# Wide filler products in the limits' search of a two-layer MoE kernel, odd rows loaded to 128 partitions, and closings dealt over tiles

### What is the reference?

```python
X = np.fft.fft(np.fft.fft(x, axis=1), axis=2).real
# first mixture
order = np.argsort(-(x @ w_gate).flatten())
for idx in order:
    tok, e = int(idx) // E, int(idx) % E
    if assigned[tok] >= 0 or counts[e] >= cap:
        continue
    assigned[tok] = e
    counts[e] += 1
for e in range(E):
    out[assigned == e] = np.maximum(x[assigned == e] @ w1[e], 0.0) @ w2[e]
# second mixture, on the output of the first
e_idx = argmax(x @ w_gate); gate_w = softmax weight; eom = sigmoid(x @ w_output_gate)
out[mask] = gate_w * eom * (np.maximum(x[mask] @ w1[e], 0.0) @ w2[e])
```

### What does the change do?

Three things. `keep_busy(n)` puts n bfloat16 products of 512 columns on TensorE, into bank 6, which nothing reads then; there are 3 after each of the 16 rounds of the five serial phases, 6 after each of the five closings, and 6 after the prefix product and its gate parts, 84 in all. The loads of odd rows and of their part of the tables go to 128 partitions in place of 112 (the arithmetic still uses 104). In the part of the search that runs beside the expert products, one tile's VectorE work at a closing is dealt out: the naming goes to the next tile, the slots and expert numbers to later ones, and at the list of places one expression goes one tile later; the last `reopen` is left out.

```diff
--- before.py
+++ after.py
@@ -41,7 +41,7 @@
 OR = QUARTER // OC
 PARTS = ((0, 2 * EC), (2 * EC, 2 * EC + 2 * OC))
 LANES = (P, OR)
-LOADED = (P, 112)
+LOADED = (P, P)
 NC = PARTS[1][1]
 PIECE_AT = (0, 2 * EC * KQ, (2 * EC + OC) * KQ, (2 * EC + OC) * KQ + OC * KREST)
 NU = 4 * B + 2
@@ -110,6 +110,7 @@
 FCH = F // P
 
 MIN2 = N // W2
+BUSY_ROUND, BUSY_CLOSE = 3, 6
 SPIN_START, SPIN_LISTS, SPIN_TURN, SPIN_KINDS, SPIN_BRANCH = 24, 12, 2, 9, 4
 HB = 4
 H_BANKS = [2, 3, 4, 7]
@@ -139,6 +140,7 @@
 CLOSE_AT = {n + 2: ph for n, ph in ACCEPT_AT.items()}
 FIRST_COMPARE_AT = {n + 3 + c: (ph + 1, c) for n, ph in ACCEPT_AT.items() if ph + 1 < E - 1 for c in range(3)}
 HOT_LAST_AT = max(CLOSE_AT) + 1
+SLOTS_AT = (min(CLOSE_AT) + 4, max(CLOSE_AT) + 2)
 COUNTED_BEHIND = {group_of(n)[0]: ph for n, ph in NEW_AT.items() if group_of(n)[0] != group_of(n + 1)[0]}
 BATCHES_AT = {PLACES_AT + 4 + b: range(b, b + 1) for b in range(BATCHES)}
 PIECES = [2, 2, 1, 1, 1, 1] + [0] * (TPE - 6)
@@ -1091,18 +1093,28 @@
                 pe.wait_ge(s_tot, n)
                 pe.matmul(to, tri_b[:], tot_b[:], start=True, stop=True).then_inc(done, 1)
 
+            def keep_busy(n):
+
+                for _ in range(n):
+                    pe.matmul(bank[6][:].rearrange("p (b r) -> p b r", r=P), ones_b[:],
+                              ones_b[:, None, :].to_broadcast([P, 4, P]), start=True, stop=True)
+
             for ph in range(SERIAL):
                 for r in range(rounds(ph)):
                     above_count(ph, r)
                     move(ph, r)
                     gate_parts(ph, r)
+                    keep_busy(BUSY_ROUND)
                 new_count(ph, ind8)
                 gate_parts(ph, rounds(ph))
+                keep_busy(BUSY_CLOSE)
 
             prefix(bank[1][:, 0:E], 1, s_pre)
             late_parts = iter(range(sum(sum(v) for v in GATE_PARTS), E * FCH))
             for _ in range(GATES_BEHIND_PREFIX):
                 gate_part(next(late_parts))
+            keep_busy(BUSY_CLOSE)
+
             def scatter(to, batch, b, ring, hot, q, first, last):
 
                 pe.wait_ge(s_lanes if ring == RING else s_slow_lanes, batch + 1)
@@ -2018,23 +2030,28 @@
                         counted_new(link, ph)
                     subtract(link)
                     shut(link, open_log)
-                    reopen(link)
+                    if ph + 1 < E - 1:
+                        reopen(link)
+                if n - 1 in CLOSE_AT:
                     name(link, open_log)
+                if n in SLOTS_AT:
                     slots(link)
-                    expert_of(link, ph)
-                    if G == FINAL_AT:
-                        expert_of(link, E - 1)
+                if n == PLACES_AT - 3:
+                    expert_of(link, SERIAL)
                 if n == HOT_LAST_AT:
                     link(dve.tensor_scalar(new_b[:, 0:NT1], taken[:, 0:NT1], 0.0, None, ALU.is_gt))
                     dve.tensor_tensor(hot8[:], hot8[:], each_e(new_b), ALU.mult).then_inc(s_new, 1)
                 if n in FIRST_COMPARE_AT:
                     ph, c = FIRST_COMPARE_AT[n]
                     compare(ph, 0, c, c + 1)
-                if n == PLACES_AT:
+                if n == PLACES_AT + 1:
+                    for slot in range(E - 2, E):
+                        expert_of(link, slot)
                     dve.tensor_scalar(surs[:, E:2 * E], alone[:], 1.0, None, ALU.not_equal)
                     link(dve.tensor_tensor(surs[:, 0:E], cnt[:], left[:], ALU.subtract))
                     link(dve.tensor_reduce(move[:], surs, AX.X, ALU.max))
                     dve.tensor_scalar(flag[:], move[:], 0.0, None, ALU.is_gt).then_inc(s_flag, 1)
+                if n == PLACES_AT:
                     dve.wait_ge(s_given, E)
                     link(dve.tensor_tensor(A, A, hot8[:].rearrange("p j e -> p e j"), ALU.add))
                     running(link)
```

### Where does the old version spend its time?

How to read it: one execution, slowest core, us unless ns; L and a number is a source line. 1 busy time by engine, 2 the same in 40 slices (tenths; PEclk the granted TensorE clock), 3 DMA queues, 4 the chain that set the end, 5 groups by cost and what they waited for, 6 DMA issues and landing times.

```text
span 1309.7 us, 30048 instructions
## 1 busy us (share of the span) xinstructions
PE 1242.3 (95%) x10052; PEld 1162.7 (89%) x10053; DVE 734.2 (56%) x2028; ACT 334.8 (26%) x830; POOL 511.9 (39%) x531
## 2 busy tenths in 40 slices
PE   7996888899898999999999989999999999999996
PEld 4785888689797888899989889999999999999995
DVE  5977888775767766754544537334333443344332
ACT  0043010232232333333333322222222222222221
POOL 0000023354646565556565634313542343445411
PEclk8997555699999999999999999999999999999998
DMA  9947232132222213131322122211322121322110
GB/s 293 270 139 250 74 122 66 29 117 73 70 69 73 65 48 98 42 104 53 101 77 77 64 83 75 76 44 36 107 80 76 48 96 46 106 76 69 48 44 18
DMA packets 64105, 114.69 MB, mean 88 GB/s; under 512 B 7737, under 2 KB 47682, under 8 KB 64017
## 3 DMA queue, kind: packets, MB, share of 16 engines
q1 hardware_dynamic: 40512, 71.15, 17.1%
q0 software_dynamic: 11808, 31.03, 7.3%
q10 hardware_dynamic: 11696, 11.36, 3.2%
HBM read 80.36 MB, written 34.45 MB: 88 GB/s over the span
## 4 chain that ended last, share of the span: by engine, by line
PE 80%; DVE 12%; DMA 4%; issue 2%; ACT 1%; SPq 0%; POOL 0%; ACTq 0%; DVEq 0%; POOLq 0%
PE bank L1180 23%; PE bank L1182 23%; PE bank L1181 23%; DMA arena<-in_x_rev 2%; PE bank L1039 2%; PE bank L1056 2%; PE bank L1331 1%; DVE arena L1786 1%; PE bank L986 1%; PE bank L1192 1%; PE bank L1111 1%; DMA spectrum<-arena 1%; PE bank L977 1%; PE bank L1008 1%; DVE hT_low L2079 1%
## 5 line engine op out<-in xcount | busy, mean ns | idle before, releaser
L1180 PE MATMUL bank<-weights_high,hT_high 128*128 (+2 forms) x1328 | 388.8, 293 | 0.1
L1182 PE MATMUL bank<-weights_high,hT_low 128*128 (+2 forms) x1328 | 379.1, 285 | 0.0
L1181 PE MATMUL bank<-weights_low,hT_high 128*128 (+2 forms) x1328 | 378.7, 285 | 0.0
L1180 PE MATMUL bank<-xT_high,weights_high 128*128 128x256 f32 (+2 forms) x1072 | 333.9, 311 | 5.1 <-DVE xT_low L2072 4.4
L1182 PE MATMUL bank<-xT_high,weights_low 128*128 128x256 f32 (+2 forms) x1072 | 330.6, 308 | 0.0
L1181 PE MATMUL bank<-xT_low,weights_high 128*128 128x256 f32 (+2 forms) x1072 | 329.6, 307 | 0.0
L1180 PEld LDWEIGHTS bank<-weights_high,hT_high 128*128 128x128 f32 x1328 | 251.3, 189 | 0.4 <-DVE hT_low L2406 0.3
L1182 PEld LDWEIGHTS bank<-weights_high,hT_low 128*128 128x128 f32 x1328 | 251.1, 189 | 0.0
L1181 PEld LDWEIGHTS bank<-weights_low,hT_high 128*128 128x128 f32 x1328 | 250.6, 189 | 0.0
L1180 PEld LDWEIGHTS bank<-xT_high,weights_high 128*128 128x128 f32 x1072 | 204.0, 190 | 18.8 <-DVE xT_low L2072 5.1
L1182 PEld LDWEIGHTS bank<-xT_high,weights_low 128*128 128x128 f32 x1072 | 203.2, 190 | 11.3
(11 more groups left out here) (282 smaller groups left out, 1399.1 us busy)
## 6 DMA issues: line engine op xcount, KB each, us to landing
arena<-middle ACTq DMA_DIRECT2D x43, 258.0 KB
spectrum<-arena SPq DMA_DIRECT2D x39, 256.0 KB, 3.0
arena<-in_w2a_t SPq DMA_DIRECT2D x8, 1024.0 KB, 5.0
raw<-in_w1a SPq DMA_DIRECT2D x8, 1024.0 KB, 5.2
raw<-in_w2a SPq DMA_DIRECT2D x8, 1024.0 KB, 5.6
raw<-in_w1b SPq DMA_DIRECT2D x8, 1024.0 KB, 5.0
raw<-in_w2b SPq DMA_DIRECT2D x8, 1024.0 KB, 5.6
arena<-in_x SPq DMA_DIRECT2D x4, 768.0 KB, 5.2
```

The lines of the kernel that those rows point to most:

```text
L1180: pe.matmul(out_, a[0], b[0], start=start, stop=False)
L1181: pe.matmul(out_, a[0], b[1], start=False, stop=False)
L1182: return pe.matmul(out_, a[1], b[0], start=False, stop=stop)
```

### What were the times without the change?

| | before |
|---|---|
| time, median of 3 | 1316.09 us (1310.38 to 1317.27) |
| profiled execution | 1311.51 us, span 1309.7 us |
| TensorE busy | 1242.3 us (95%) |
| VectorE busy | 734.2 us (56%) |
| chain that ended last | PE 80%, DVE 12%, DMA 4% |
| mean granted TensorE clock of the core | 0.936 of full |

### Faster or slower?

Run time stayed within half a per cent, up by 0.48%.

The kernel after takes 1319.82 us (median of 10 runs, 1318.37 to 1322.27) against 1314.32 us for the kernel before in the same runs: a ratio of 1.0048, 95% interval 1.0032 to 1.0063. It is slower by half a per cent. The profiled execution has a span of 1316.6 us against 1309.7 and a mean granted clock of 0.942 against 0.936.

A forecast was written before the change was run, and what follows sets the result against it. In the serial search the chain between TensorE and VectorE, neither full, sets the time. Savings of 5 to 7 us (waits), 1 to 2 (lists) and 1 (closings) made 9 us less, 1307 us, 8 in 10 between 1298 and 1325.

The forecast's parts named there:

- the wide products, bursts of six above all, bring the clock back and it then holds: Serial search: 512-column products, bursts of 6 above all, raise TensorE's clock from 1.2 GHz in the first phases; it then holds.
- The value of a full clock: Serial search: a full clock takes 5 to 7 us from VectorE's 13.2 us of waiting for TensorE.
- they fit where TensorE waits: Search rounds: wide products, 0.21 us each, 0.64 us a round, fit into TensorE's 10.1 us of waiting for comparisons.
- The way out that was named: Search: clock stays at 1.2 GHz, 84 wide products put about 16 us onto the chain, 1332 us; slower by over 0.5%: 0.21.
- The closings were counted at 1 us: Expert products: dealing out closings wins at most the 4.4 us waited for VectorE's x pieces, 3.3 excluded; 1 us counted.
- The loads were priced at nothing: Start of kernel: loads to 128 partitions move about 1 MB more, priced at nothing, 1.5 us either way.

### Why was the prediction wrong?

The forecast was 1307 us, 9 us less; the kernel takes 5.5 us more, which is still inside the range of 1298 to 1325 us. The main cause of the slowdown is the 84 wide products in the search. Put into the kernel before by themselves they cost 20 us (ratio 1.0151), and taken out of the changed kernel they leave it at 1299.5 us, 15 us below the kernel before.

1. **The step that failed: that the wide products, bursts of six above all, bring the clock back and it then holds.** This rested on a stretch that kept its clock with 1.11 us of work in 6 us. That stretch came straight after dense work, and its last microsecond was the start of the fall: TensorE's last product ended at 113.1 us, the clock was 1.00 of full until 117, 0.88 from 117 to 118 and 0.50 from 118 on. It showed how a clock is lost, not how it is held. In the changed kernel the clock came to full only for a moment twice and was 0.50 to 0.59 of full in each stretch of 20 us between 132 and 232 us. Even with twelve products in each place it was 0.77 to 0.84 in the stretches of 20 us from 132 to 252 us, and the kernel took 1349.6 us.

2. **The value of a full clock was taken as given.** 5 to 7 us were counted as saved from VectorE's 13.2 us of waits. With the clock at 2.4 GHz a count of 78 narrow products took 2.11 us in place of 2.24, and the wait for the move 0.27 in place of 0.28. Of what stands in the chain only the eight gate products became clearly shorter, by 0.8 us, and three wide products at full clock, 0.64 us, take most of that. Worked out from these, a full clock all through would give at most 0.13 + 0.82 - 0.64 = 0.3 us a round, or 4 to 5 us for the 15 rounds that have gate parts; that estimate leaves out the five closing counts, about 0.2 us each, and was not run as a kernel. The kernel before agrees: in a round with nothing in front of its count, at half clock, the marks came 3.69 us after the first comparison began, and with the eight gate products in front 3.93 us.

3. **That they fit where TensorE waits.** The 10.1 us of waiting for comparisons were taken as room for them. But 6.5 us of these are the one wait before the first count, when the search begins, and 1.5 us lie before the second; in the other 14 rounds there were 2.0 us together. There the gate parts already held TensorE until a comparison was ready, and the wide products stand behind these and before the counts: the three began the counts later by nearly the 1.4 us they take at half clock. VectorE waited 21.3 us before the marks in place of 7.4, and 6.5 in place of 1.4 before the closing counts. With the bursts of six alone the kernel was 7 us slower than with none, and the three per round account for the other 13. With 8 columns in place of 512 the same 84 products cost nothing.

4. **The way out that was named was right in its mechanism, and near in its price.** "The clock stays at half and 16 us come onto the chain" was 21 us by the profile's stages and 20 us by the products alone. It was given as the less likely case, and the time of 1332 us was too high because the other two parts gained more than was counted.

5. **The closings were counted at 1 us and gave 9.** From the list of waits only 4.4 us were read, all in one line, of which 3.3 were taken for the start of the expert products. They were not: that wait ended at 424 us, and another of 3.5 us, which ended at 350 us, stood in a second line of the list, that of the products that turn the x pieces. Both lay behind a closing, in which VectorE had 9.6 and 8.2 us of work between two x pieces, and in the 5 us behind them the clock was 0.67 and 0.66 of full. With the closings alone dealt out the kernel took 0.9932 of the time, 9 us less with 3 either way; how much of it is the clock and not the 6.8 us of waits is not shown. With only the naming dealt out the first of the two waits fell to 0.8 us and the second to 1.1, but a new one of 2.7 us stood one x piece later, and from the list of rows to the end the kernel took 1060.7 us, hardly less than the 1061.3 with the old closings and the same loads.

6. **The loads were priced at nothing and gave 6 to 7 us.** The bytes grew by 1 MB, as counted, but the rate grew more: 418 GB/s in place of 328 from 3 to 20 us. With this part alone the ratio was 0.9947. With 120 partitions the search began at 125.5 us and with 104 at 123.1 us, in place of 118.3 to 119.0 with 112 and 112.6 to 114.9 with 128. So of the widths tried only the full 128 is fast, and it is not the bytes; why is open.

### What carries over to other kernels?

Before buying a higher clock, price what the critical chain would gain: products so narrow that they take 27 to 29 ns each at either clock gain almost nothing, and filler must stand where the engine is idle and not in front of what another engine waits for. When a change has several parts, measure them apart; here two gains of 15 us together were hidden under one loss of 20. Read all lines of a wait list that name the same releaser, and look up when each long wait happened.

### What did the runs show of the hardware that was not expected?

- With the odd rows sent to 104, 112 or 120 partitions, the loads from 3 to 20 us moved 307 to 328 GB/s (together with those that went to 128 in the same stretch) with DMA engines 0.99 to 1.02 busy; with all of them at 128 it was 413 to 419 GB/s.
- TensorE busy for 18 to 19 of 20 us, with three products of 512 columns in each round, had 0.50 to 0.59 of its clock; with twelve in each place it went between the two levels, 0.77 to 0.84 in most stretches.
- Twice the clock made 78 products of 32 x 8 only 6% faster (2.11 us against 2.24), so 27 ns each in place of 29.
